# The token list written once a slot, the last block in token order, the first slot's numbers first

## What was changed

The list of the sorted tokens holds the first 15 tiles only (`ST = NT - MTT`). GpSimd writes one tile of it a slot, in slots 2 to 16, behind the low part of the rows and ahead of the first half of `h_t`, where it wrote two a slot at the end of slots 2 to 10. The three gathers for the first block of the gated part move from the ends of slots 14 to 16 to the same place in slots 17 to 19, and `first_mean` to slot 20. The last block takes its 384 tokens in token order: their scales and places in `y_slots` are copied on chip, and SyncE stores the output rows in three plain stores, each as soon as it is copied. VectorE splits the first five blocks of weights of the gated part before it scales the first rows, where it did so after them. Before the first slot TensorE reads its expert and place ahead of the transposes, with 5, 2 and 2 filling matmuls around these reads where 11 stood, and reads the second slot's numbers behind the first multiplication.

```diff
--- before.py
+++ after.py
@@ -44,7 +44,7 @@
 QSB = 4
 XO = 7
 WARM = 12
-SPINS = 11
+SPINS = 5
 DV = DH + 1
 SCALE = DH ** -0.5
 NEG = -1e9 / SCALE
@@ -66,6 +66,7 @@
 MT = 384
 MTT = MT // P
 NM = N // MT
+ST = NT - MTT
 FC = F2 // P
 BLOCK = 2 * CH
 
@@ -73,7 +74,6 @@
           ("out", 1, 6), ("gate", 2, 4), ("val", 2, 5), ("out", 2, 7)]
 EARLY = 5
 HOT = 6
-FIRST_GATHERS = [14, 15, 16]
 PLACE = {(m, g): at for m, g, at in BLOCKS}
 ORDER = {(m, g): n for n, (m, g, at) in enumerate(BLOCKS)}
 PASSES = [(0, 0), (0, 1), (1, 0)]
@@ -243,7 +243,7 @@
 
         X = nc.dram_tensor("x_rows", (N, D), FP32).ap()
         YS = nc.dram_tensor("y_slots", (SLOTS * P, D + 1), FP32).ap()
-        LIST = nc.dram_tensor("sorted_list", (N, 2), FP32).ap()
+        LIST = nc.dram_tensor("sorted_list", (ST * P, 2), FP32).ap()
 
 
         ps = nc.alloc_psum_tensor("ps", [P, 8, 512], FP32)
@@ -332,6 +332,7 @@
         list_loaded = sem("list_loaded")
         scale_sq_ready = sem("scale_sq_ready")
         h_last_low = sem("h_last_low")
+        last_stored = sem("last_stored")
         first_mean_ready = sem("first_mean_ready")
         mean_ready = sem("mean_ready")
         root_ready = sem("root_ready")
@@ -496,6 +497,14 @@
                     src = (v_gate if name == "gate" else v_val)[:, g * 512:(g + 1) * 512]
                 chunk(2 + n % 2, src.rearrange("(c p) n -> p c n", p=P), before=E * EC + (n - 3 if n < 2 else n - 1))
 
+
+            for t in range(MTT):
+                row = pinned(out[(ST + t) * P:(ST + t + 1) * P, :])
+
+                sp.wait_ge(o_copied, ST + t + 1)
+                sp.dma_start(row, o_buf[t][:, :]).then_inc(last_stored, 16)
+            sp.wait_ge(last_stored, 16 * MTT)
+
         @block.gpsimd
         def _(pool):
             pool.memset(ident[:, :], 0.0).then_inc(cst_mem, 1)
@@ -606,6 +615,12 @@
             def slot_step(s, ring, gather=True, x=True, pick=True, low=True):
                 if x:
                     x_low_part(s + 1)
+                if 2 <= s < ST + 2:
+                    list_tokens(s - 2)
+                elif ST + 2 <= s < NT + 2:
+                    gather_tile(s - ST - 2)
+                elif s == NT + 2:
+                    first_mean()
                 if low:
                     h_low_part(s, 0, picked=gather)
                 if gather:
@@ -646,13 +661,15 @@
 
             def list_tokens(t):
 
+                if t == 0:
+                    pool.wait_ge(pairs_ready, 1)
                 pool.indirect_dma_start(out=LIST, out_offset=bass.IndirectOffsetOnAxis(list_at[:, t:t + 1], 0),
                                         in_=pairs[:, t, :], in_offset=None).then_inc(list_stored, 16)
 
             def gather_tile(i):
                 t = i % MTT
 
-                slots = min(i + E, SLOTS)
+                slots = min(i + E + MTT, SLOTS) if i < ST else SLOTS
                 pool.wait_ge(y_stored, 16 * slots)
                 if i >= MTT:
 
@@ -660,6 +677,16 @@
                 pool.indirect_dma_start(out=y_in[:, t, :], out_offset=None, in_=YS[0:slots * P, :],
                                         in_offset=bass.IndirectOffsetOnAxis(y_rows[:, i:i + 1], 0))\
                     .then_inc(y_loaded[t], 16)
+
+            def first_mean():
+                pool.wait_ge(list_loaded, 16)
+                pool.tensor_tensor(scale_sq[:, :], listed[:, :, 0], listed[:, :, 0], ALU.mult)\
+                    .then_inc(scale_sq_ready, 1)
+                pool.wait_ge(scale_sq_ready, 1)
+                for t in range(MTT):
+                    pool.wait_ge(y_loaded[t], 16)
+                pool.tensor_tensor(rms[:, :].unsqueeze(2), y_in[:, :, D:D + 1], scale_sq[:, 0:MTT].unsqueeze(2),
+                                   ALU.mult).then_inc(first_mean_ready, 1)
 
             def scatter_out(i):
                 t = i % MTT
@@ -667,33 +694,18 @@
                 pool.indirect_dma_start(out=out, out_offset=bass.IndirectOffsetOnAxis(listed[:, i, 1:2].bitcast(U32), 0),
                                         in_=o_buf[t][:, :], in_offset=None).then_inc(o_stored[t], 16)
 
-            for s in range(SLOTS):
-                slot_step(s, s % 2, gather=s + 3 < SLOTS, x=1 < s + 1 < SLOTS, pick=s + 4 < SLOTS, low=s + 1 < SLOTS)
-                if s == 2:
-                    pool.wait_ge(pairs_ready, 1)
-                if 2 <= s < 2 + NT // 2:
-                    for t in range((s - 2) * 2, (s - 1) * 2):
-                        list_tokens(t)
-                if s in FIRST_GATHERS:
-                    gather_tile(FIRST_GATHERS.index(s))
-                if s == FIRST_GATHERS[-1] + 1:
-                    pool.wait_ge(list_loaded, 16)
-                    pool.tensor_tensor(scale_sq[:, :], listed[:, :, 0], listed[:, :, 0], ALU.mult)\
-                        .then_inc(scale_sq_ready, 1)
-                    pool.wait_ge(scale_sq_ready, 1)
-                    for t in range(MTT):
-                        pool.wait_ge(y_loaded[t], 16)
-                    pool.tensor_tensor(rms[:, :].unsqueeze(2), y_in[:, :, D:D + 1], scale_sq[:, 0:MTT].unsqueeze(2),
-                                       ALU.mult).then_inc(first_mean_ready, 1)
-
-            for mm in range(1, NM + MTT):
+            slot_step(0, 0, x=False)
+            for s in range(1, SLOTS):
+                slot_step(s, s % 2, gather=s + 3 < SLOTS, x=s + 1 < SLOTS, pick=s + 4 < SLOTS, low=s + 1 < SLOTS)
+
+            for mm in range(1, NM + 2):
                 for t in range(MTT):
                     if mm >= MTT:
                         scatter_out((mm - MTT) * MTT + t)
                     if mm < NM:
                         gather_tile(mm * MTT + t)
             for t in range(MTT):
-                pool.wait_ge(o_stored[t], 16 * NM)
+                pool.wait_ge(o_stored[t], 16 * (NM - 1))
 
         @block.scalar
         def _(act):
@@ -868,10 +880,10 @@
                     slot_step(i * 2 + r + 1, (r + 1) % 2)
             for s in range(13, SLOTS):
                 slot_step(s, s % 2, more=s + 1 < SLOTS)
-                if s == 13:
-                    act.wait_ge(list_stored, 16 * NT)
-                    act.dma_start(listed[:, :, :], LIST.rearrange("(p t) w -> p t w", t=NT)).then_inc(list_loaded, 16)
-                if s == FIRST_GATHERS[-1] + 2:
+                if s == ST + 2:
+                    act.wait_ge(list_stored, 16 * ST)
+                    act.dma_start(listed[:, 0:ST, :], LIST.rearrange("(p t) w -> p t w", t=ST)).then_inc(list_loaded, 16)
+                if s == NT + 2:
                     act.wait_ge(first_mean_ready, 1)
                     act.activation(rms[:, :], rms[:, :], ACT.Sqrt, bias=eps[:, 0:1], scale=1.0 / D)\
                        .then_inc(root_ready, 1)
@@ -1159,7 +1171,9 @@
 
             dve.wait_ge(routed, 3)
             link(dve.tensor_copy(pairs[:, :, 0], tok_scale[:, :]))
-            link(dve.tensor_copy(m_count[:, :], r_upto[:, :, NT]))
+            link(dve.tensor_copy(listed[:, ST:NT, 0], tok_scale[:, ST:NT]))
+            link(dve.tensor_copy(y_rows[:, ST:NT], r_dest[:, ST:NT]))
+            link(dve.tensor_copy(m_count[:, :], r_upto[:, :, ST]))
             link(dve.tensor_tensor_scan(m_end[:, :], one8[:, :], m_count[:, :], 0.0, ALU.mult, ALU.add))
             link(dve.scalar_tensor_tensor(m_pad[:, :], r_tiles[:, :], float(P), m_count[:, :], ALU.mult, ALU.subtract))
 
@@ -1169,7 +1183,7 @@
             link(dve.tensor_tensor(m_past[:, :, :], m_past[:, :, :],
                                    m_pad[:, 0:E - 1].unsqueeze(1).to_broadcast([P, NT, E - 1]), ALU.mult))
             link(dve.tensor_reduce(m_sum[:, :], m_past[:, :, :], AX.X, ALU.add))
-            link(dve.tensor_tensor(y_rows[:, :], m_sum[:, :], pos_no[:, :], ALU.add))
+            link(dve.tensor_tensor(y_rows[:, 0:ST], m_sum[:, 0:ST], pos_no[:, 0:ST], ALU.add))
 
 
             link(dve.tensor_tensor(m_back[:, :], m_end[:, :], m_count[:, :], ALU.subtract))
@@ -1182,7 +1196,7 @@
             link(dve.tensor_scalar(m_hi_i[:, :], m_at[:, :], P.bit_length() - 1, None, ALU.logical_shift_right))
             dve.tensor_copy(m_lo[:, :], m_lo_i[:, :])
             link(dve.tensor_copy(m_hi[:, :], m_hi_i[:, :]))
-            link(dve.tensor_scalar(m_lo[:, :], m_lo[:, :], float(NT), None, ALU.mult))
+            link(dve.tensor_scalar(m_lo[:, :], m_lo[:, :], float(ST), None, ALU.mult))
             dve.wait_ge(ids_set, 1)
             dve.tensor_tensor(list_at[:, :], m_lo[:, :], m_hi[:, :], ALU.add).then_inc(pairs_ready, 1)
             split_expert(1, 1)
@@ -1275,16 +1289,14 @@
                 dve.tensor_tensor(h_t[:, 1, rows, :], ps[:, 4 + half, :].rearrange("p (c t) -> p c t", c=4),
                                   h_t[:, 0, rows, :].bitcast(FP32), ALU.subtract).then_inc(h_last_low, 1)
 
+            end = nc.vector.value_load(tab_end[0:1, E - 2:E - 1], min_val=1, max_val=SLOTS + 1)
+            dve.wait_ge(slots_done, end)
+            for n in range(EARLY):
+                split_block(n)
```

(14 more changed lines are left out.)

## What the kernel has to compute

```python
# attention: q, k, v of shape (4, 8, 576, 64); masks of 32 neighbours (4 heads)
# and of every 32nd position (4 heads); its output is x, (2304, 512)
logits = x @ w_gate                       # (2304, 8)
e_idx = np.argmax(logits, axis=1)
gate_w = softmax(logits)[np.arange(N), e_idx]
eom = sigmoid(x @ w_output_gate)
for e in range(8):
    mask = e_idx == e
    h = np.maximum(x[mask] @ w1[e], 0.0)  # 512 -> 1024
    ye = h @ w2[e]                        # 1024 -> 512
    out[mask] = gate_w[mask, None] * eom[mask, e, None] * ye

xn = x / np.sqrt(np.mean(x * x, -1) + 1e-6) * rms_g   # x is now that out
g = xn @ w_gate2                          # 512 -> 1536
y = (g * sigmoid(g) * (xn @ w_val)) @ w_out           # 1536 -> 512
```

## Where the time went without the edit

| | |
|---|---|
| median of 3 runs | 969.95 us (963.99 to 970.08) |
| profiled execution: time, span | 970.06 us, 968.4 us |
| TensorE busy | 924.6 us, 95% of the span |
| GpSimd busy | 284.7 us, 29% |
| granted clock of TensorE, 163 to 203 us in three stretches | 0.69, 1.00, 1.00 |
| granted clock, 203 to 320 us and 320 to 480 us | 0.93, 1.00 |
| TensorE busy and DMA share, 500 to 930 us | 430.0 of 430 us, 0.07 |
| first multiplication of the first slot, and of slots that waited for nothing | 8.40 us, 5.46 us |
| issue of a list write, 18 in all: shortest, median, longest | 0.97, 1.00, 3.38 us |
| GpSimd idle before h_t in a slot without a late one (190 to 330 us) | 3.9 to 6.0 us |
| second multiplications starting at 356.48, 382.71, 408.95: steps (one late gather of `y_slots` each) | 26.23, 26.24 us |
| last matmul, end of the last copy to `o_buf`, issue of the last scatter | 956.07, 956.79, 958.24 us |
| VectorE idle before 490.36 us | 37.7 us |

### Its profile

How to read it: one execution, slowest core, us unless ns; L and a number is a source line. 1 busy time by engine, 2 the same in 40 slices (tenths; PEclk the granted TensorE clock), 3 DMA queues, 4 the chain that set the end, 5 groups by cost and what they waited for, 6 DMA issues and landing times.

```text
span 968.4 us, 16796 instructions
## 1 busy us (share of the span) xinstructions
PE 924.6 (95%) x5595; PEld 808.2 (83%) x5596; DVE 453.4 (47%) x754; ACT 327.3 (34%) x765; POOL 284.7 (29%) x316
## 2 busy tenths in 40 slices
PE   9999985998988999999999999999999999999994
PEld 6888863887866887788889999999999999999993
DVE  5888877852506066756056333323333333333222
ACT  5666660443433344454332112112122112111110
POOL 3333342556767368845310000100010011001001
PEclk9999996998999999999999999999999999999998
DMA  7777863654346167426021000000010010000000
GB/s 169 179 182 178 254 230 112 226 175 153 130 125 186 53 217 238 141 87 217 22 98 45 22 12 12 25 31 11 22 33 11 22 33 32 0 0 34 1 1 32
DMA packets 93974, 90.78 MB, mean 94 GB/s; under 512 B 65808, under 2 KB 66256, under 8 KB 93936
## 3 DMA queue, kind: packets, MB, share of 16 engines
q1 hardware_dynamic: 82048, 62.96, 22.1%
q0 software_dynamic: 8144, 20.75, 6.6%
q10 hardware_dynamic: 3744, 6.59, 1.8%
HBM read 74.25 MB, written 16.02 MB: 93 GB/s over the span
## 4 chain that ended last, share of the span: by engine, by line
PE 86%; POOL 7%; ACT 2%; DVE 2%; issue 1%; DMA 1%; ACTq 0%; SPq 0%; POOLq 0%; DVEq 0%
PE ps L1605 31%; PE ps L1623 15%; PE ps L1508 12%; PE ps L1527 11%; PE ps L1369 3%; PE ps L1347 3%; PE ps L1357 2%; POOL h_t L603 2%; POOL sorted_list L649 2%; PE ps L1323 2%; PE ps L1539 1%; PE ps L1337 1%; PE ps L1481 1%; POOL x_in L587 1%; PE ps L1425 1%
## 5 line engine op out<-in xcount | busy, mean ns | idle before, releaser
L1605 PE MATMUL ps<-n_t,arena 128*128 (+1 forms) x1728 | 312.8, 335 | 0.0
L1605 PEld LDWEIGHTS ps<-n_t,arena 128*128 128x128 f32 x1728 | 303.4, 188 | 6.1
L1508 PE MATMUL ps<-arena,x_t 128*128 x600 | 154.0, 414 | 12.5 <-POOL x_t L594 10.0
L1623 PE MATMUL ps<-arena,u_split 128*128 128x512 f32 x648 | 162.8, 395 | 0.9 <-DVE u_split L1244 0.9
L1508 PEld LDWEIGHTS ps<-arena,x_t 128*128 128x128 f32 x600 | 117.6, 200 | 39.3 <-POOL x_t L594 12.1
L1527 PE MATMUL ps<-arena,h_t 128*128 x600 | 145.1, 395 | 1.1 <-DVE h_t L1275 1.1
L1623 PEld LDWEIGHTS ps<-arena,u_split 128*128 128x128 f32 x648 | 119.5, 188 | 23.5 <-ACT u_split L916 1.3
L1527 PEld LDWEIGHTS ps<-arena,h_t 128*128 128x128 f32 x600 | 110.5, 188 | 26.2 <-issue 4.1
L1237 DVE TENSOR_TENSOR act_u<-act_u,ps 128x384 f32<-128x384 f32 x72 | 39.7, 552 | 178.1 <-ACT act_u L905 178.1
L1036 DVE CAST arena<-stage 128x2048 fp32r<-128x2048 f32 x39 | 67.5, 1730 | 115.8 <-PE ps L1527 114.1
L603 POOL TENSOR_TENSOR h_t<-h_raw_t,h_t 128x512 fp32r<-128x512 f32 x48 | 81.9, 1707 | 105.7 <-ACT h_raw_t L837 105.2
(11 more groups left out here) (189 smaller groups left out, 927.7 us busy)
## 6 DMA issues: line engine op xcount, KB each, us to landing
stage<-in_moe_w_dram SPq DMA_DIRECT2D x30, 1024.0 KB, 5.6
y_slots<-y_out ACTq DMA_DIRECT2D x25, 256.5 KB, 2.8
x_g<-x_rows SPq DMA_DIRECT2D x18, 256.0 KB, 6.2
v_local<-in_v_dram SPq DMA_DIRECT2D x24, 128.0 KB, 2.8
stage<-in_moe_w_gate_dram SPq DMA_DIRECT2D x3, 1024.0 KB, 5.3
stage<-in_moe_w_val_dram SPq DMA_DIRECT2D x3, 1024.0 KB, 5.0
stage<-in_moe_w_out_dram SPq DMA_DIRECT2D x3, 1024.0 KB, 5.3
qk_in<-in_q_dram SPq DMA_DIRECT2D x24, 96.0 KB
```

The lines of the kernel that those rows point to most:

```text
L1508: last = mm_(ps[:, f, :], x_t[:, pa, cc, :], arena[:, bass.ds(off + col, 512)], start=cc == 0 and n == 0, stop=cc == KD - 1 and n == 2)
L1605: last = mm_(ps[:, 2 * n + j % 2, 0:MT], arena[:, col:col + P], rows, start=cc == 0 and i == 0, stop=cc == KD - 1 and i == 2)
L1623: last = mm_(ps[:, 4 + t, :], u_split[:, j % 2, pa, t * P:(t + 1) * P], arena[:, at + pb * CH:at + pb * CH + 512], start=j == 0 and i == 0 ...
```

## Forecast, written ahead of the run

TensorE was taken to set the time where the change acts, 12.27 us a slot. Sum: 969.95 - 21.8 (slots) - 1.5 (reads) - 1.0 (clock) - 1.5 (end) = 944.2 us; predicted 944.5, range 940.5 to 951.

## Measured

Faster: a run takes 2.9% less time than it did.

The changed kernel takes 940.01 us (median of 4 runs, 939.84 to 940.27), the kernel before 970.02 us (median of 4, 963.99 to 972.67); the ratio is 0.9708, with a 95% interval of 0.9677 to 0.9738.

A forecast was written before the change was run, and what follows sets the result against it.

The forecast's parts named there:

- The forecast for the slots: 20 slots from 202.81 to 470.75 us: all five late slots go once the issues follow x_t, saving 21.8 us.
- The forecast that the issue fits ahead of the hidden rows' low part: Slots: an issue of 1.0 us, 3.4 at worst, fits GpSimd's idle 4 to 6 us before the next h_t.
- The feared case: Issue ahead of h_t makes GpSimd late 1.7 us in 18 slots, 30 us given back: 975 us; slower 0.01.
- The step that failed: Kernel's end: SyncE's store starts right after the copy, the last scatter was issued 1.4 us after it; saves 1.5 us.
- The first slot: Start of the slots: number reads ahead of the transposes save 1.5 us, a less cold first multiplication 1 us.
- reads: First slot: the 1.75 us of issue for TensorE's number reads come ahead of the transposes, saving 1.5 us.
- clock: First slot: the first multiplication ran cold, 8.40 us, 2.9 above the usual 5.46; 1 us of that is saved.
- The moved work of VectorE: VectorE's moved work has 38 us of idle time before the end of the stage and costs nothing.

## Afterwards

### Why the time fell by 30 us and not by 26

**The main cause is the place and the number of GpSimd's list writes in the slots: 20.2 of the 30.0 us.** The kernel before issued two list writes a slot between two of GpSimd's duties, ahead of the low part of the next rows, and a gather there in three later slots. Where VectorE was splitting weights at that time an issue took up to 3.4 us instead of 1.0, and the low part came late. In three slots with two such writes TensorE stood still for up to 3.2 us and then ran at 1.2 GHz for some microseconds; in two slots with one such gather it lost 1.7 us each at full clock. The 20 slots took 267.94 us before, and 247.78 us with one issue a slot behind that low part. With the new placement alone, put in the kernel before, they took 247.87 us; with the placement alone undone in the changed kernel, 262.69 us, and the kernel 954.3 us in place of 940.0. With one issue a slot at the old place they took 255.62 us, and the kernel 948.0: taken in this order, 5.3 us come from three writes fewer, 7.1 from one issue a slot instead of two, and 7.8 from the place behind the low part. In the new place the issue falls in time that GpSimd spent waiting for ScalarE, and TensorE never waits for the low part of the rows.

The Trainium skill, page "SBUF — State Buffer", section "Who interferes with whom", says that GpSimd is kept from generating a DMA's descriptors while VectorE holds the port pair that the two share. The trace agrees as far as it can show this: twelve of the 18 list writes before took 0.97 to 1.03 us, and the six under VectorE's splits 2.73 to 3.38 us. A loaded DMA does not make an issue long by itself: with VectorE idle an issue took 0.99 us at a DMA share of 0.95, and with VectorE busy 3.24 us at 0.24. The same section has `tensor_tensor`, the operation of VectorE's subtraction, as one that did not stall a DMA in a probe; here an issue of 2.73 us from 222.64 us had no other work of VectorE beside it than such a subtraction (222.25 to 224.54 us), and the measurement decides.

**The forecast for the slots, 21.8 us, was right in its cause and 1.6 us too high.** It read the loss from the steps between second multiplications, where the table of waits showed only 10.0 us, and put the difference down to the clock. Of the 11.8 us between, the clock makes up some 8.0: the 16 matmuls behind the three long waits took 6.78, 5.51 and 6.64 us instead of 3.64, at a granted clock of 0.55, 0.69 and 0.56. Another 3.0 us lay in the two slots with a late gather, at a granted clock of 1.00. With the new place all of it came back. What it missed is that not every slot went to 12.27 us: the second multiplication took 5.78 us in place of 5.49 in slots with a split (251.41 us is one), and one step lost 0.35 us in addition. In one such multiplication, from 214.32 us, the second half waited for GpSimd's low part of the hidden rows, which ended at 216.94 us, and started at 217.08; that this is the cause in all of them was not tried. The 20 slots are 2.4 us above 20 times 12.27, where 0.7 had been counted.

**The forecast that the issue fits ahead of the hidden rows' low part held.** It needed 2.9 to 3.3 us in the seven slots with a split, and GpSimd still had 0.23 to 0.62 us to spare there. The feared case, GpSimd late in each of 18 slots and 30 us given back, did not come: the changed kernel has a single wait of 0.5 us for that low part, in an early slot without any list write ahead of it.

**The step that failed is the end: 1.5 us were forecast, 9.1 us came.** The forecast counted how much earlier the last rows are stored by SyncE than by a scatter. It put at nothing what comes after the transfer, once GpSimd's last wait is over. In the kernel before the last bytes moved at 960.8 us of 968.4, and nothing was seen in the 7.6 us behind them. With SyncE's stores the last bytes moved 0.8 us before the end. Giving GpSimd a wait for these same stores, and no other work, put 6.5 us back (946.5 us); giving it the scatters in place of these stores put 9.7 us back (949.7 us). So some 6.5 us belong to what follows GpSimd's last wait, whatever that wait is for, and the other 2 to 3 us to the scatters themselves, their issues (0.97 and 0.30 us each) and their landing. In the changed kernel GpSimd's last scatter is issued at 867 us, 70 us before the end, so its ending is hidden under the last block. What GpSimd does in these 6.5 us, the profile doesn't name.

**The first slot was forecast at 2.5 us (reads 1.5, clock 1.0) and gave 0.9.** The first matmul came 0.7 us earlier after the router's end (6.31 against 7.04 us): the issue ahead of it fell from 1.75 to 0.23 us, but four filling matmuls, held by the wait for the router's table, ended at 159.90 us, and only then came the transposes. The first multiplication took 7.45 us instead of 8.40. That makes 1.7 us up to the first slot's second multiplication, and 0.8 of them went again by the third's, where TensorE waited 0.5 us for GpSimd's low part of the hidden rows: that came only 0.6 us earlier than before (192.12 against 192.70), while TensorE was 1.6 us earlier. With the reads put back behind the transposes, the kernel took 941.2 us, 1.15 us more, but its router ended 2.0 us later and its first multiplication ran at full clock (5.74 us), so the share of the reads is not settled.

**The moved work of VectorE cost nothing**, as forecast: from the 23rd slot's second multiplication to the last matmul both kernels take 485.3 us.

The sum: 20.2 + 0.9 + 9.1 - 0.1 = 30.1 us by the rounded stretches (the spans differ by 30.0), against 21.8 + 2.5 + 1.5 = 25.8 forecast. The miss at the end (7.6 us) was partly covered by those of the slots and of the first slot (3.2 us, the other way); that the forecast came within 4.5 us of the time is in this part luck.

### What to carry to other kernels

A helper engine's DMA issue belongs behind the duty that the critical engine waits for next, in time in which the helper waits anyway; there, 18 writes cost no more than 15. Price a late helper by the steps of the critical engine and not by the table of waits: with one write a slot at the old place the table showed 1.1 us for the low part of the rows, and the kernel lost 8.0. And look at the silent stretch between the last transfer and the end of the span: where it is long, as behind GpSimd here, let that engine's last wait be over early, and another one do the last stores.

### What the runs showed that was not expected

- A single wait at the end of GpSimd's program costs 6.5 us (940.0 to 946.5 us), if it is for the last stores. Without it 0.8 us pass from the last transfer to the end, with it 7.3 us.
- With one list write a slot at the old place, a delay of the rows' low part that TensorE's table of waits shows as 0.2 us lengthened the step by 1.3 us: 0.34 us of issue, 16 matmuls in 3.92 us instead of two thirds of 5.46 (3.64), four transposes in 0.63 instead of 0.44 us stand beside it in the chain. What makes them longer at a granted clock of 1.00 was not tried.
- TensorE's clock at the first slot differs from kernel to kernel: the first 24 matmuls took 8.40 us before, 7.45 in the changed kernel, and 5.74 in the changed kernel with the start of the first slot put back, whose instructions there are those of the kernel before. The granted clock over 7 us at them was 0.64, 0.76 and 1.00; what set it is open. A difference of a microsecond there is no measure of an edit.
